# Global queries that read the strips' value blocks in place of a second copy of the value rows

**Trace summary.** How to read it: one execution, slowest core, us unless ns; L and a number is a source line. 1 busy time by engine, 2 the same in 40 slices (tenths; PEclk the granted TensorE clock), 3 DMA queues, 4 the chain that set the end, 5 groups by cost and what they waited for, 6 DMA issues and landing times.

```text
span 714.4 us, 15831 instructions
## 1 busy us (share of the span) xinstructions
PE 688.1 (96%) x6546; PEld 609.3 (85%) x6546; DVE 319.7 (45%) x901; ACT 242.5 (34%) x598; POOL 139.3 (19%) x114
## 2 busy tenths in 40 slices
PE   6858999999999999999999999999999999999997
PEld 3537888888888888999999988888799999999997
DVE  2786335433543343111222221131476666676664
ACT  3655343434342233221222211111234433333443
POOL 0152100000000014311225300202022222222222
PEclk9988999999999999999999999999999999999999
DMA  9899364834640246226156845315242220323000
GB/s 323 348 360 382 117 228 157 278 114 158 217 143 4 90 119 188 95 88 192 60 143 197 249 119 161 108 58 178 64 126 88 86 73 32 97 64 94 33 33 32
DMA packets 84424, 101.71 MB, mean 142 GB/s; under 512 B 8832, under 2 KB 66432, under 8 KB 84352
## 3 DMA queue, kind: packets, MB, share of 16 engines
q1 hardware_dynamic: 83984, 100.17, 42.7%
q10 hardware_dynamic: 368, 0.52, 0.3%
HBM read 71.06 MB, written 29.62 MB: 141 GB/s over the span
## 4 chain that ended last, share of the span: by engine, by line
PE 89%; DVE 4%; DMA 3%; ACT 2%; issue 1%; POOL 1%; SPq 0%; ACTq 0%; DVEq 0%
PE u_ps L524 40%; PE y_ps L524 27%; PE s_ps L524 15%; PE t_ps L575 4%; PE o_ps L524 3%; DMA two<-in_kq 2%; DMA w_raw<-in_wall 1%; DVE xn L774 1%; DVE w_raw L848 0%; DVE ln_n L841 0%; DVE bst L818 0%; POOL w_lo L1091 0%; ACT xn L982 0%; DVE gmax L766 0%; ACT eg_sb L957 0%
## 5 line engine op out<-in xcount | busy, mean ns | idle before, releaser
L863 DVE SCALAR_TENSOR_TENSOR hb<-u_ps,hb 128x384 fp32r<-128x384 f32 (+1 forms) x48 | 28.9, 602 | 176.0 <-ACT hb L1010 176.0
L524 PE MATMUL u_ps<-xc,w_hi 128*128 128x274 f32 x512 | 100.3, 290 | 0.0
L880 DVE SCALAR_TENSOR_TENSOR conv_h<-relu_h,conv_sb,conv_h 128x272 f32<-128x272 f32 x128 | 88.8, 694 | 4.6
L524 PE MATMUL u_ps<-xn,w_hi 128*128 128x256 f32 x448 | 86.5, 291 | 0.1
L1106 POOL TENSOR_TENSOR hb<-gated,hb 128x272 fp32r<-128x272 f32 x64 | 54.8, 857 | 155.3 <-ACT hb L1040 155.3
L1010 ACT ACTIVATE hb<-u_ps 128x384 fp32r<-128x384 f32 (+1 forms) x48 | 25.3, 527 | 175.6 <-PE u_ps L524 175.6
L524 PEld LDWEIGHTS u_ps<-xc,w_hi 128*128 128x128 f32 x512 | 81.6, 190 | 0.2
L1091 POOL TENSOR_TENSOR w_lo<-w_raw,w_hi 128x1024 fp32r<-128x1024 f32 x22 | 52.5, 2385 | 127.0 <-ACT w_hi L1000 126.9
L524 PE MATMUL u_ps<-xc,w_lo 128*128 128x274 f32 x256 | 74.7, 292 | 0.0
L524 PEld LDWEIGHTS u_ps<-xn,w_hi 128*128 128x128 f32 x448 | 71.4, 192 | 3.3 <-DVE xn L774 0.7
L524 PE MATMUL u_ps<-xb,w_hi 128*128 128x384 f32 (+1 forms) x256 | 72.2, 363 | 0.0
(11 more groups left out here) (108 smaller groups left out, 1357.8 us busy)
## 6 DMA issues: line engine op xcount, KB each, us to landing
vv<-in_vx SPq DMA_DIRECT2D x16, 1300.0 KB, 8.9
w_raw<-in_wall SPq DMA_DIRECT2D x22, 512.0 KB, 4.1
two<-in_kq SPq DMA_DIRECT2D x15, 704.0 KB, 7.2
xc<-y_parts SPq DMA_DIRECT2D x8, 1092.0 KB, 6.2
y_parts<-yT SPq DMA_DIRECT2D x16, 512.0 KB, 4.0
xn_parts<-xn SPq DMA_DIRECT2D x14, 512.0 KB, 5.8
xb<-xn_parts SPq DMA_DIRECT2D x14, 512.0 KB, 6.8
y_first<-y_sb SPq DMA_DIRECT2D x17, 256.0 KB, 2.3
```

The source lines that it names most:

```text
L524: return nc.tensor.matmul(out, lhsT, rhs, start=start, stop=stop)
L863: v.scalar_tensor_tensor(out=lo, in0=u_ps[n % 2][:, 0:width], scalar=0.0, in1=hi.bitcast(f32), op0=ALU.max, op1=ALU.subtract).then_inc(hlo ...
L880: v.scalar_tensor_tensor(out=cv, in0=h[:, n:CN + n], scalar=conv_sb[:, f, n:n + 1], in1=cv, op0=ALU.mult, op1=ALU.add).then_inc(cv_ok, 1)
```

**Timings so far.**

| | before |
|---|---|
| median of 3 runs | 715.03 us (713.99 to 716.25) |
| profiled execution | 716.22 us, span 714.4 us |
| PE, DVE, ACT, POOL busy | 96%, 45%, 34%, 19% of the span |
| PE busy from 62.6 to 258.0 us | 194.97 of 195.40 us |
| PE busy from 40.0 to 62.6 us | 13.77 of 22.60 us |
| DMA busy share, 0-20, 20-40, 40-62.6 us | 0.92, 0.90, 0.99 |
| value loads (`vv`) | 16 of 1300 KB |

**Computes.**

```python
k_all = np.concatenate([k_g, k_l], axis=2)
v_all = np.concatenate([v_g, v_l], axis=2)
out_g = np.matmul(sm(scale * np.matmul(q_g, k_all.transpose(0, 1, 3, 2))), v_all)
s_ll = np.where(np.abs(pos[:, None] - pos[None, :]) <= 32, scale * np.matmul(q_l, k_l.transpose(0, 1, 3, 2)), -1e9)
out_l = np.matmul(sm(np.concatenate([s_lg, s_ll], axis=-1)), np.concatenate([v_g, v_l], axis=2))
x = np.concatenate([out_g, out_l], axis=2)        # then (B, S, 512)
x = x + np.maximum(layer_norm(x) @ w_ch1, 0) @ w_ch2
h = np.maximum(x @ w_in, 0);  c = conv3(h, conv_w)  # depthwise over positions
out = (h * sigmoid(c)) @ w_out
```

**Modification.** The value tile keeps the 16 strip blocks and loses the 4 plain ones. The global queries' products take the blocks of strips 1, 4, 7, 10, 13 and 15, six in place of five, and the weights of rows that stand in two of them are set to zero in one. For this the exponentials are written to six blocks of 128 columns by six ScalarE instructions in place of two, and six blocks are transposed, 4 and 2, in place of 4 and 1. The tile of the exponentials is zeroed once, at the start, in its whole width.

```diff
@@ -17,7 +17,7 @@
 NHEADS = BATCH * HEADS
 NGROUPS = NHEADS // GH
 STRIPS = SL // SG
-VC = STRIPS + SL // P
+G_STRIPS = (1, 4, 7, 10, 13, 15)
 TWOS = NHEADS // 2
 KT = DM // P
 CN = S // 2
@@ -232,10 +232,10 @@
         x_glo = sb(xs, "x_glo", [P, D])
         a = ExitStack()
         two = [sb(a, f"two{r}", [P, HEADW]) for r in range(SLOTS)]
-        vv = [sb(a, f"vv{r}", [P, 2, VC * DV]) for r in range(SLOTS)]
+        vv = [sb(a, f"vv{r}", [P, 2, STRIPS * DV]) for r in range(SLOTS)]
         m_sb = [sb(a, f"m_sb{r}", [P, 512]) for r in range(2)]
         e_sb = [sb(a, f"e_sb{r}", [P, 512]) for r in range(2)]
-        eg_sb = sb(a, "eg_sb", [P, 5 * P])
+        eg_sb = sb(a, "eg_sb", [P, 6 * P])
         probs = [sb(a, f"probs{r}", [P, 512]) for r in range(PSLOTS)]
         a.close()
         xs.close()
@@ -583,9 +583,9 @@
                 kind, n = use
                 if kind == "G0":
                     pe.wait_ge(gexp_ok, n + 1)
-                    transposed(use, [eg_sb[:, P * c:P * (c + 1)] for c in range(1, 5)])
+                    transposed(use, [eg_sb[:, P * c:P * (c + 1)] for c in range(4)])
                 if kind == "G1":
-                    transposed(use, [eg_sb[:, 0:P]])
+                    transposed(use, [eg_sb[:, P * c:P * (c + 1)] for c in range(4, 6)])
                 if kind == "LN":
                     i = LN_ORDER.index(n)
                     pe.wait_ge(lnn_ok, i + 1)
@@ -620,12 +620,12 @@
                     pe.wait_ge(o_ok, o_before(k) + 1)
                 read_from_bank(("G1", G))
                 s0, s1 = (P_IDX[(kind, G)] % PSLOTS for kind in ("G0", "G1"))
-                chunks = [(s0, c, STRIPS + c) for c in range(4)] + [(s1, 0, 0)]
+                chunks = [(s0 if c < 4 else s1, c % 4, G_STRIPS[c]) for c in range(6)]
                 for i, (slot, c, vc) in enumerate(chunks):
                     for hh in range(GH):
                         last = mm(bank[SG * hh:SG * (hh + 1), 0:DV],
                                   probs[slot][:, P * c + SG * hh:P * c + SG * (hh + 1)],
-                                  vv[(2 * G + hh // 2) % SLOTS][:, hh % 2, DV * vc:DV * (vc + 1)], i == 0, i == 4)
+                                  vv[(2 * G + hh // 2) % SLOTS][:, hh % 2, DV * vc:DV * (vc + 1)], i == 0, i == 5)
                 last.then_inc(pv_ok, 1)
 
             def up(n):
@@ -889,7 +889,7 @@
 
             v.memset(ones, 1.0).then_inc(ones_ok, 1)
             v.memset(minus_half[:, :], -0.5)
-            v.memset(eg_sb[:, 0:P], 0.0).then_inc(const_ok, 1)
+            v.memset(eg_sb[:, :], 0.0).then_inc(const_ok, 1)
             dve.wait_ge(mask_in, 16)
             dve.wait_ge(warm_ok, 1)
             for s in range(END):
@@ -952,14 +952,25 @@
                 if G > 0:
                     act.wait_ge(t_ok, T_IDX[("G1", G - 1)] + 1)
                 src = g_ps(G)
-                nc.scalar.activation(eg_sb[:, SG:2 * SG], src[:, 0, 256:288], ACT.Exp,
+
+                def blocks(c, first, pairs, slot):
+
+                    n = min(64, 288 - 32 * first)
+                    to = eg_sb[:, 32 * slot:32 * slot + 96 * pairs].rearrange("p (i n) -> p i n", n=96)[:, :, 0:n]
+                    of = src[:, c, 32 * first:32 * first + n * pairs].rearrange("p (i n) -> p i n", n=n)
+                    return nc.scalar.activation(to, of, ACT.Exp, bias=gbias[:, r:r + 1], scale=D ** -0.5)
+
+                blocks(0, 0, 3, 0)
+                blocks(0, 6, 1, 8)
+                blocks(1, 0, 2, 11)
+                blocks(1, 4, 1, 16)
+                nc.scalar.activation(eg_sb[:, 608:640], src[:, 1, 192:224], ACT.Exp,
                                      bias=gbias[:, r:r + 1], scale=D ** -0.5)
-                nc.scalar.activation(eg_sb[:, P:].rearrange("p (c n) -> p c n", c=2), src[:, :, 0:256], ACT.Exp,
-                                     bias=gbias[:, r:r + 1], scale=D ** -0.5).then_inc(gexp_ok, 1)
+                blocks(1, 7, 1, 21).then_inc(gexp_ok, 1)
 
             def probabilities(use):
                 k, i = T_IDX[use], P_IDX[use]
-                slot, width = i % PSLOTS, P if use[0] == "G1" else 512
+                slot, width = i % PSLOTS, 2 * P if use[0] == "G1" else 512
                 act.wait_ge(t_ok, k + 1)
                 if i >= PSLOTS:
                     act.wait_ge(pv_ok, values_of(P_SEQ[i - PSLOTS]) + 1)
@@ -1143,9 +1154,9 @@
     for n in range(STRIPS):
         around = blocks[n:n + 3]
         rows += [around[0], vg, *around[1:]] if n % 2 == 0 else [*around[:2], vg, around[2]]
-    vx = np.concatenate(rows + [vl], axis=1)
+    vx = np.concatenate(rows, axis=1)
     vx = np.concatenate([vx, np.ones(vx.shape[:2] + (1,), np.float32)], axis=2)
-    vx = vx.reshape(NHEADS, VC, P, DV).transpose(0, 2, 1, 3).reshape(NHEADS, P, VC * DV)
+    vx = vx.reshape(NHEADS, STRIPS, P, DV).transpose(0, 2, 1, 3).reshape(NHEADS, P, STRIPS * DV)
 
     def weights(up, down):
         ft = down.shape[0] // P
```

**Forecast.** Loads were taken to bound the kernel up to about 62 us, TensorE from 62.6 to 258 us. The terms, -3.2 + 2.4 + 1.4 = +0.6 us on 715.0, led to a forecast of 715.2 us, between 711.3 and 718.3.

**Effect.** Run time stayed within half a per cent, up by 0.46%.

| | before | changed |
|---|---|---|
| median | 716.02 us (713.99 to 716.58) | 718.86 us (717.53 to 720.39) |
| ratio | 1 | 1.0046, 95% interval 1.0031 to 1.0061 |
| span of the profiled execution | 714.4 us | 716.9 us |
| PE, DVE, ACT, POOL busy | 688.1, 319.7, 242.5, 139.3 us | 689.3, 319.5, 247.8, 139.3 us |
| moved by DMA | 101.71 MB | 97.45 MB |

The kernel became slower by 0.46% by the ratio of the executions, about 3.3 us; the two medians differ by 2.8. The forecast was 715.2 us, at most 718.3.

What follows compares the result with a forecast made beforehand.

Steps and rivals of the forecast that it cites:

- the first term: In the start, bound by loads: value loads of 16 blocks instead of 20 gain about 3.2 us.
- The first half of that term: Two shorter value loads ahead of the query and key load end the chain's wait about 1.6 us sooner.
- The second half: Two shorter value loads ahead of the weight block: 1.6 us gained of VectorE's 1.92 us wait.
- ScalarE's term: Six exponentials for two, ahead of the layer norm's copy in groups 2, 4 and 6: 3 x 0.8 = 2.4 us added.
- TensorE's term: One more transpose (0.16 us) and four more value products (0.07 us) per group: 1.4 us for six groups behind 60 us.
- The way to the slower side: Near 718 us if the weight block comes no earlier against VectorE's work and copies slip 1 us or more; slower 0.29.

**Why the forecast was wrong.**

The main cause of the outcome: ScalarE's exponentials of the global queries became six instructions in place of two. They stand on the path at which TensorE waits for the layer norm's copy, and the shorter loads do not pay for them together with TensorE's sixth block. With the two instructions put back and all the rest of the change kept, the kernel took 715.71 us, ratio 0.9996 (0.9986 to 1.0006) to the kernel before, where the whole change gave 1.0046.

The forecast was a sum of three terms: -3.2 us from the loads, +2.4 from ScalarE, +1.4 from TensorE, together +0.6 us. On 715.0 that is 715.6; the 715.2 that was forecast is 0.4 below its own sum. Measured were +2.8 us between the medians and +2.5 us between the two profiled spans.

- The step that failed is the first term, that the start gains 3.2 us from shorter loads. With the loads cut and nothing else changed the kernel took 713.91 us against 715.96, a gain of 2.1 us (1.1 to 3.2 by its interval), and in its trace only 0.2 us of gain are there when the start ends (the maximum of the third group's scores at 59.04 us in place of 59.24). In the trace of the whole change only 0.62 us are left when the start ends, and the added exponentials of the third group take 0.61 back at once.
- The first half of that term was that the first wait, for queries and keys behind two value loads, ends 1.6 us sooner. TensorE's scores behind it start 1.53 us sooner with the change and 1.67 with the loads alone cut, but only 0.78 to 0.98 sooner in the four other traces with the shorter loads, so the nearness of 1.53 to 1.6 is partly luck. It did not matter: TensorE next stops between the 26th and the 27th of 32 value products, in the trace before and in all six with the shorter loads, and comes out of this wait at 23.47 to 23.77 us in all six, however early it came to it (the wait is 0.49 to 2.48 us long). Before it came out at 24.29, so that 0.5 to 0.8 us of the 1.6 get through, 0.59 in the changed kernel. The profile names nothing that it waits for; one packet of the instruction queue moves between 20 and 25 us in each of these traces, and whether the wait is for that was not tested.
- The second half, 1.6 us from a weight block that lands sooner, was no gain at all. I read that VectorE waited 1.92 us for the block and took the wait for the limit. But VectorE's scaling of it runs beside GpSimd's subtraction for the block ahead of it, and wherever it began while that ran it ended 0.54 to 0.56 us behind it, 18 times in eight traces. Before the change it ended 0.55 us after GpSimd (46.37 and 45.82); with the loads alone cut, and with the change less TensorE's sixth block, it began 1.2 and 2.4 us sooner and ended 0.55 and 0.54 us after GpSimd. The instruction grew from 1.04 to 2.00 and 2.81 us instead. In the changed kernel VectorE's wait fell from 1.92 to 0.59 us, but its scaling ended only 0.63 us sooner, because GpSimd's subtraction began only 0.65 us sooner; that is the 0.62 us that the start gained.
- The Trainium skill says as much in "SBUF — State Buffer", section "Who interferes with whom": a VectorE instruction with two inputs in SBUF contends with a GpSimd instruction that reads SBUF, over a shared port pair that it calls an exclusive lock, and the order of issue decides which of the two is blocked. The traces agree: the same instruction took 0.68 us with GpSimd idle, and also where it began first, and then GpSimd's took 2.55 us in place of 2.35 to 2.39.
- ScalarE's term had the right place and mechanism. In the trace it is 0.61 + 0.54 + 0.53 = 1.7 us, the time that each of the three places grew by from the group's maximum to the layer norm's second part, in place of the 2.4 forecast: the six instructions take 0.57 us longer than the two until the next one starts, not 0.8 (0.14 for each added one in place of 0.2), and TensorE's wait for the copy behind the fifth group grew from 0.17 to 0.71 us. By the times it is more: taking the four instructions away brings 718.86 to 715.71, 3.1 us; between the two profiled spans it is 2.0. With them taken away in the third, fifth and seventh group alone, those with a copy behind them, the kernel took 716.94 us against 715.52 (1.0013, interval 0.9999 to 1.0028), which does not settle where the rest lies.
- TensorE's term was right: with the sixth block's transposes and products left out the kernel took 717.14 us against 715.52 (1.0017, interval 1.0007 to 1.0027), and the trace shows 0.46 us less for every two groups in the stage that TensorE bounds, 3 x 0.46 = 1.4 us for six groups.
- By the medians of these kernels, each against the kernel before that was run beside it, the sum is -2.1 us for the loads alone, +3.1 for the four exponentials and +1.2 for the sixth block (2.8 - 1.6), together 2.2 against the 2.8 measured; by the ratios it is -0.30% + 0.50% + 0.29% = 0.49% against 0.46%. Each of them is uncertain by about 1 us, and they need not add: with all the added work and the long loads the kernel was 0.45% slower (719.71 us against 715.96), not 0.50% + 0.29%.
- The way to the slower side was named beforehand, with 718 us: no gain from the weight block, and ScalarE's delay. Nothing was gained from the weight block, as said there, though the block did come sooner (44.29 us in place of 45.24); of the first 1.6 us only some 0.6 were left, and ScalarE's delay was 0.5 to 0.6 us a copy, not 1 or more. I held this for the less likely case.

Left open is the difference between the 1.7 us of ScalarE's instructions that the trace accounts for and the 3.1 us between the medians. Part of it may be TensorE's clock after the wait, told below. The mean granted clock of whole executions was 0.9865 in the 8 of the changed kernel and 0.9882 in the 12 with the two instructions put back. An estimate from these is at most 0.0017 x 717 = 1.2 us, if TensorE bounds wherever the clock is low. For the loads alone (0.9896 in 11 executions against 0.9880 in 24) the same estimate is at most 1.1 of the 2.1 us. That the exponentials or the loads change the clock was not tested by itself.

**What to carry to other kernels.**

A wait that one engine shows for a load is worth its length only if nothing else ends at the same place: look at what the waiting instruction will run beside once the load is early, on VectorE above all at GpSimd's work. An engine that is 34% busy can still be the one that sets the end; count the instructions that stand in its queue ahead of work that the bounding engine waits for, and price each by the distance from one start to the next in a row of such instructions, which here was shorter than two rows of different widths gave (0.14 us, not 0.2). Bytes that are no longer loaded gain only what the first compute chain behind them lets through; here 4.3 MB fewer gave 2.1 us at best, of which the trace shows 0.2 at the end of the start, and splitting two instructions into six cost more.

**What the runs showed of the hardware.**

Four more exponentials in a row cost 0.57 us, 0.14 us each, though a single one of 32 columns takes 0.29 us and one of 512 takes 0.68: back to back they overlap (the first of the six, at 59.52 us, is 0.42 us long, and the next starts at 59.84). The Trainium skill gives, in "ScalarE: Activation LUTs", section "Rules for kernel authors", about 0.3 us for each instruction plus 0.83 ns per element. The single instructions agree with that; the six in a row do not: an estimate that adds up instructions by that rule is 4 x 0.3 = 1.2 us for the four added ones over the same columns, twice the measured 0.57.

TensorE's granted clock after its wait for the layer norm's copy in the third group was not the same in all profiled executions. In the changed kernel TensorE had been idle for 3.14 us before the transposes at 62.61 us, and from 64 to 66 us the granted clock (third figure from the end) was at 1.2 GHz:

```profile
64.00:66.00 2.00, 2.00 (x11) 2.00 (x11) 0.00 (x0) 0.16 (x1) 1.13 (x1) 0.50 0.68 215
```

With the sixth block left out on TensorE it had been idle for 2.79 us, and the clock stayed at 2.4 GHz:

```profile
64.00:66.00 2.00, 2.00 (x66) 1.63 (x68) 0.65 (x2) 0.98 (x2) 1.17 (x1) 1.00 0.75 234
```

The stretch from the layer norm's second part in the third group to that in the fifth took 70.87 us in the first and 68.97 us in the second. The sixth block accounts for 0.46 us of that, so that the rest, 1.4 us, goes with the clock. Two other pairs of traces with equal work on TensorE give 0.8 us (69.79 before the change, 68.99 with the loads alone cut) and 1.5 us (70.30 with two exponentials in all groups, 68.78 with two in the third, fifth and seventh alone). The clock fell in five of the eight traces: before the change (idle for 2.53 us), with two exponentials in all groups (2.52), with the value rows at the old distance (2.73), with the added work and the long loads (3.12) and with the whole change (3.14). It stayed with the loads alone cut (2.17), with two exponentials in three groups (2.36) and with the sixth block left out (2.79). The length of the idle time alone does not decide it, since the clock fell after 2.52 us and not after 2.79; how often it falls in which kernel is not on record, only the mean over each execution. This is as large as the effects that were looked for here, and one reason that the times of one kernel spread over 2 to 5 us may have.
